# Second dense layer: seven block products for a pair of tiles in place of eight, and the layer unrolled by pairs

**Profile.** The page is one execution under the profiler, slowest core; times in us unless marked ns, Lnnn a source line. Parts: engine busy times, 40 slices in busy tenths (PEclk is TensorE's granted clock), DMA queues, the critical chain, the costliest instruction groups (busy, mean ns, idle before and its releaser), DMA issues.

```text
span 868.3 us, 13401 instructions
## 1 busy us (share of the span) xinstructions
PE 855.3 (99%) x4966; PEld 755.7 (87%) x4966; DVE 492.5 (57%) x1036; ACT 317.6 (37%) x572; POOL 257.3 (30%) x371
## 2 busy tenths in 40 slices
PE   8999999999999999999999999999999999999998
PEld 7899999999888888888888889999998888888886
DVE  7766666666548865433443344344757655656664
ACT  6656566565432223222322222232243323232322
POOL 5656656565569992000000000000600000000000
PEclk9999999999999999999999999999999999999999
DMA  8665757564403322000000000000210000000000
GB/s 148 149 139 124 162 126 157 131 151 97 118 25 103 112 89 62 1 1 0 1 1 1 0 1 1 1 1 1 89 57 13 12 25 25 24 24 24 13 24 36
DMA packets 86359, 49.27 MB, mean 57 GB/s; under 512 B 65056, under 2 KB 73248, under 8 KB 86304
## 3 DMA queue, kind: packets, MB, share of 16 engines
q1 hardware_dynamic: 83760, 47.94, 22.8%
q10 hardware_dynamic: 2544, 0.59, 0.4%
HBM read 27.28 MB, written 4.72 MB: 37 GB/s over the span
## 4 chain that ended last, share of the span: by engine, by line
PE 89%; DVE 7%; issue 2%; ACT 1%; POOL 0%; POOLq 0%; ACTq 0%
PE ps_h L1265 8%; PE ps_h L1267 8%; PE ps_h L1266 8%; PE ps_y L1280 7%; PE ps_y L1282 7%; PE ps_y L1281 7%; PE ps_v L631 7%; PE ps_hid L1541 4%; PE ps_r L1570 4%; PE ps_s L546 4%; PE ps_hid L1543 4%; PE ps_hid L1542 4%; PE ps_r L1572 4%; PE ps_r L1571 4%; DVE spent L948 3%
## 5 line engine op out<-in xcount | busy, mean ns | idle before, releaser
L1384 DVE TENSOR_TENSOR xT<-xT 128x512 f32<-128x512 f32 (+1 forms) x80 | 60.3, 754 | 133.7 <-ACT xT L1340 133.7
L1265 PE MATMUL ps_h<-x_hi,win 128*128 128x512 f32 (+1 forms) x320 | 117.7, 368 | 0.0
L1267 PE MATMUL ps_h<-x_hi,win 128*128 128x512 f32 (+1 forms) x320 | 117.5, 367 | 0.0
L1282 PE MATMUL ps_y<-g_hi,wout 128*128 128x512 f32 (+1 forms) x320 | 117.5, 367 | 0.0
L1281 PE MATMUL ps_y<-g_lo,wout 128*128 128x512 f32 (+1 forms) x320 | 117.5, 367 | 0.0
L1266 PE MATMUL ps_h<-x_lo,win 128*128 128x512 f32 (+1 forms) x320 | 117.5, 367 | 0.0
L1280 PE MATMUL ps_y<-g_hi,wout 128*128 128x512 f32 (+1 forms) x320 | 117.4, 367 | 0.0
L631 PE MATMUL ps_v<-v_raw,pT 128*128 128x65 f32 (+1 forms) x960 | 107.6, 254 | 1.2 <-DVE t_loc L1046 1.2
L631 PEld LDWEIGHTS ps_v<-v_raw,pT 128*128 128x128 f32 (+1 forms) x960 | 101.3, 173 | 6.9 <-issue 4.7
L948 DVE CUSTOM_DVE_ANT_0 spent<-ps_s,mask 128x576 f32<-128x576 f32 (+4 forms) x160 | 81.6, 539 | 42.4 <-PE ps_s L546 41.6
L767 ACT ACTIVATE pT<-ps_x 128x512 f32<-128x512 f32 (+3 forms) x128 | 64.1, 501 | 94.5 <-PE ps_x L613 93.6
(11 more groups left out here) (164 smaller groups left out, 1685.7 us busy)
## 6 DMA issues: line engine op xcount, KB each, us to landing
stacked<-cut SPq DMA_DIRECT2D x56, 288.0 KB, 5.2
out<-res SPq DMA_DIRECT2D x18, 256.0 KB, 2.0
v_raw<-in_v SPq DMA_DIRECT2D x32, 128.0 KB, 3.2
stage<-in_moe_w_in SPq DMA_DIRECT2D x16, 256.0 KB, 2.7
stage<-in_moe_w_out SPq DMA_DIRECT2D x16, 256.0 KB, 2.6
k_raw<-in_k SPq DMA_DIRECT2D x28, 128.0 KB, 2.5
q_raw<-in_q SPq DMA_DIRECT2D x28, 128.0 KB, 3.6
stage<-in_moe_w_in SPq DMA_DIRECT2D x4, 512.0 KB, 3.8
```

Of the source, the lines that this page charges most:

```text
L1265: pe.matmul(out, hi, x_hi[:, k, 0:n], start=(k == 0), stop=False)
L1267: ins = pe.matmul(out, lo, x_hi[:, k, 0:n], start=False, stop=(k == KT - 1))
L1282: ins = pe.matmul(out, wout[:, f, LO, w], g_hi[:, r, 0:n], start=False, stop=(f == FT - 1))
L1384: dve.tensor_tensor(r, r, r, ALU.mult).then_inc(square_done, 1)
```

**Timings so far.**

| what | value |
|---|---|
| median of 3 runs | 870.47 us (870.35 to 870.52) |
| the profiled execution | 870.0 us, its span 868.3 us |
| PE busy | 855.3 us, 99% of the span |
| DVE, ACT, POOL busy | 492.5, 317.6, 257.3 us |
| granted clock | 1.00 throughout |
| chain that ended last | PE 89%, DVE 7%, issue 2%, ACT 1% |
| stretch 780 to 800 us: PE, DVE, ACT, POOL busy | 20.00, 12.96, 6.62, 1.16 us |

**Reference program.**

```python
# attention (heads 8, dim 64, B 4, S 576) gives x of 2304 x 512, then two layers:
def moe(x, w_in, w_out, s, b):          # w_in 512 x 2048, w_out 2048 x 512
    r = np.maximum(x @ w_in, 0.0)
    return (s * (r * r) + b) @ w_out

def moe2(x, w_in, w_out, g_ln):         # w_in 512 x 1024, w_out 1024 x 512
    h = x @ w_in                        # the product that the change is about
    e = np.exp(h - h.max(-1, keepdims=True))
    solu = h * (e / (e.sum(-1, keepdims=True) + 1e-9))
    mu = solu.mean(-1, keepdims=True)
    var = ((solu - mu) ** 2).mean(-1, keepdims=True)
    return ((solu - mu) / np.sqrt(var + 1e-6) * g_ln) @ w_out
```

**Patch.** The rows of a pair of tiles a, b and the inner 512 are taken as a 2 x 2 matrix A of blocks, the weights as a 2 x 2 matrix B of blocks of 256 x 512. The hidden product of the pair is formed from seven block products (six matmuls each) in Winograd's order. POOL makes four sums of the input blocks (S1 to S4) and their low parts; four differences of the weight blocks (T1 to T4) are made once. DVE joins the products in four additions per pair, ACT copies two of them to SBUF. The matmuls that add to a joined product go on in the same PSUM bank. The layer's loops are gone; the order is written out by pairs, and the softmax work of two tiles is interleaved. The weights are cut by ACT, DVE and POOL in other steps than before, and the input of the layer's first pair earlier. Cut to its core:

```diff
 def tensor(pe):
-    def program(t, par):
-        hidden_ready(t)
-        hidden(t, par, 0, range(KT))
-        hidden(t, par, 1, range(KT // 2))
-        if within(t, -1):
-            turn(t - 1, 1 - par)
-        hidden(t, par, 1, range(KT // 2, KT))
-        if within(t, -1):
-            output(t - 1, 1 - par, range(FT))
+    def product(p, out, first, b_of, adds=False):
+        y = y_of[p % 2]
+        for i in range(HALF):
+            hi, lo = y[:, HI, first + i, :], y[:, LO, first + i, :]
+            b_hi, b_lo = b_of(i, HI), b_of(i, LO)
+            pe.matmul(out, hi, b_hi, start=(i == 0 and not adds), stop=False, skip_group_check=adds)
+            pe.matmul(out, hi, b_lo, start=False, stop=False, skip_group_check=adds)
+            ins = pe.matmul(out, lo, b_hi, start=False, stop=(i == HALF - 1), skip_group_check=adds)
+        return ins
+    def upper_tile(p):
+        pe.wait_ge(y_lo_done, RAW * (p + 1))
...
+        need(pe, solu_done, 2 * p - 1)
+        product(p, C11, A11, plain(B11)).then_inc(first_done, 1)
+    def sums_product(p):
+        pe.wait_ge(s_lo_done, p + 1)
...
+        product(p, C12, S2, crossed(T2)).then_inc(product_done, 1)
+    def lower_products(p):
...
+        need(pe, solu_done, 2 * p)
+        product(p, C21, S3, crossed(T3)).then_inc(product_done, 1)
+    def shared_product(p):
...
+        product(p, C22, S1, crossed(T1)).then_inc(product_done, 1)
+    def upper_ends(p):
+        pe.wait_ge(first_kept, p + 1)
+        product(p, C11, A12, plain(B21), adds=True)
+    def lower_ends(p):
+        pe.wait_ge(joined, JOINS * p + 3)
+        product(p, C12, S4, plain(B22), adds=True).then_inc(hid_done, 1)
+        pe.wait_ge(joined_kept, p + 1)
+        product(p, C21, A22, crossed(T4), adds=True).then_inc(hid_done, 1)
+    def program(p):
+        a, b = 2 * p - 2, 2 * p - 1
+        upper_tile(p)
+        turn(a)
+        sums_product(p)
+        lower_products(p)
+        turn(b)
+        shared_product(p)
+        upper_ends(p)
+        lower_ends(p)
+        output(a, range(FT))
+        if p < PAIRS - 1:
+            output(b, range(FT))
+    def last_outputs():
+        b, c, d = TILES - 3, TILES - 2, TILES - 1
+        output(b, range(FT - 3))
+        turn(c)
+        output(b, range(FT - 3, FT))
+        output(c, range(2))
+        turn(d)
+        output(c, range(2, FT))
+        output(d, range(FT))
 def vector(dve):
+    def join_first(p):
+        dve.wait_ge(product_done, PRODUCTS * p + 1)
+        dve.wait_ge(first_kept, p + 1)
+        dve.tensor_tensor(U2[:, :], C12, P1[:, :], ALU.add).then_inc(joined, 1)
+    def join_second(p):
+        dve.wait_ge(product_done, PRODUCTS * p + 2)
+        dve.wait_ge(joined, JOINS * p + 1)
+        dve.tensor_tensor(C21, C21, U2[:, :], ALU.add).then_inc(joined, 1)
+    def join_shared(p):
+        dve.wait_ge(product_done, PRODUCTS * p + 3)
+        dve.tensor_tensor(C12, C22, U2[:, :], ALU.add).then_inc(joined, 1)
+        dve.wait_ge(joined_kept, p + 1)
+        dve.tensor_tensor(C22, C22, U3[:, :], ALU.add).then_inc(joined, 1)
...
+        for p in range(2, PAIRS):
+            a, b = 2 * p - 2, 2 * p - 1
+            turned_low(a, 0)
+            turned_low(a, 1)
+            join_first(p)
+            join_second(p)
+            turned_low(b, 0)
+            join_shared(p)
+            turned_low(b, 1)
+            for step in (maximum, multiply, spread_of, normalise):
+                step(2 * p)
+                step(2 * p + 1)
 def scalar(act):
+        for p in range(2, PAIRS):
+            a, b = 2 * p - 2, 2 * p - 1
+            keep_first(p)
+            turned_high(a)
+            keep_joined(p)
+            turned_high(b)
+            if p + 1 < PAIRS:
+                round_y(p + 1)
+                round_sums(p + 1)
+            exponentials(2 * p)
+            exponentials(2 * p + 1)
+            copy_result(a)
...
 def gpsimd(pool):
+    def sum_rows(p):
...
+        pool.tensor_tensor(summed[:, 0:2, :], block(b, 0), block(b, 1), ALU.add).then_inc(sum_made, 1)
+        pool.tensor_tensor(summed[:, 4:6, :], block(a, 0), block(b, 0), ALU.subtract).then_inc(sum_made, 1)
+        pool.wait_ge(sum_made, n + 1)
+        pool.tensor_tensor(summed[:, 2:4, :], summed[:, 0:2, :], block(a, 0), ALU.subtract).then_inc(sum_made, 1)
+        pool.wait_ge(sum_made, n + 3)
+        pool.tensor_tensor(summed[:, 6:8, :], block(a, 1), summed[:, 2:4, :], ALU.subtract).then_inc(sum_made, 1)
+    def prepare(p):
+        sum_rows(p)
+        cut_lows(pool, p)
+        cut_sums(p)
+    cut_sums(0)
+    scale_vout(range(STAGED))
+    prepare(1)
+    cut_vout(range(STAGED))
+    scale_vout(range(STAGED, FT - 2))
+    sum_rows(2)
+    power(0)
+    scale_vout(range(FT - 2, FT))
+    cut_vout(range(STAGED, FT - 2))
+    power(1)
+    cut_vout(range(FT - 2, FT))
+    cut_lows(pool, 2)
+    cut_sums(2)
+    for p in range(1, PAIRS):
+        if 2 < p + 1 < PAIRS:
+            prepare(p + 1)
+        power(2 * p)
+        power(2 * p + 1)
```

More of the change, by code:

```diff
@@ L59, in vin @@
     def vin(self, k):
-        at = 2 * (k % 2)
-        return self.rows[:, at:at + 2, :].rearrange("p two f -> p (two f)")
+        at = 2 * (k // 2)
+        return self.rows[:, at:at + 2, :]
     def load_win(self, sp, f):
@@ L1197, in sync @@
         sp.wait_ge(wout_cut, FT)
[L1198 to L1210, removed]
+        stage.load_vin(sp, 2)
     def gpsimd(pool):
@@ L1430, in solu_mlp @@
     TILES = TOKENS // P
+    PAIRS = TILES // 2
     NH = FF // 512
-    assert DM == 512 and NH == 2 and TILES % 2 == 0
+    HALF = KT // 2
+    assert DM == 512 and NH == 2 and HALF == 2 and TILES % 2 == 0 and PAIRS > 3
     def sb(name, shape, dt=F32):
@@ L1447, in solu_mlp @@
-    nT_hi, nT_lo = (sb(f"nT_{x}", [P, FT, P], F32R) for x in ("hi", "lo"))
-    spare_hi, spare_lo = (sb(f"nT_spare_{x}", [P, FT, P], F32R) for x in ("hi", "lo"))
+    A11, A12, A22, S1, S2, S3, S4 = (HALF * n for n in range(7))
+    BLOCKS = HALF * 7
+    summed = sb("summed", [P, 8, P])
+    P1, U2 = sb("P1", [P, 512]), sb("U2", [P, 512])
+    y_next = sb("y_next", [P, 2, BLOCKS, P], F32R)
+    U3 = sb("U3", [P, 512])
+    nT = [sb(f"nT{s}", [P, 2, FT, P], F32R) for s in range(2)]
+    t_cut = sb("t_cut", [P, HALF, 2, 2, 2, 512], F32R)
@@ L1449, in solu_mlp, with columns @@
+    y_first = sb("y_first", [P, 2, BLOCKS, P], F32R)
+    small = sb("small", [P, 512])
+    SMALL = 32
+    def columns(at, n):
+        return [small[:, s * SMALL + at:s * SMALL + at + n] for s in range(2)]
+    neg_max, esum, inv, inv2, var, rstd, factor = (columns(n, 1) for n in range(7))
+    moments, all_stats = columns(8, 2), columns(16, 6 * NH)
+    stats = [c.rearrange("p (h n) -> p h n", h=NH) for c in all_stats]
     expo = [sb(f"expo{s}", [P, FF]) for s in range(2)]
     res = [sb(f"res{s}", [P, DM]) for s in range(2)]
-    neg_max = [sb(f"neg_max{s}", [P, 1]) for s in range(2)]
@@ L1452, in solu_mlp @@
[L1452 to L1457, removed]
-    minus_half = stage.minus_half
-    rstd = sb("rstd", [P, 1])
-    factor = sb("factor", [P, 1])
+    minus_half = stage.minus_half
+    y_of = [y_first, y_next]
+    flat = win[:, :, :, :].rearrange("p f two n -> p (f two n)")
+    B_WORDS, VOUT = 3 * 512, 6
+    b_cut = [[flat[:, (2 * i + part) * B_WORDS:(2 * i + part + 1) * B_WORDS].rearrange("p (b n) -> p b n", n=512)
+              for part in range(2)] for i in range(HALF)]
@@ new lines, in solu_mlp @@
+    vout_hi, vout_lo = (win[:, VOUT + part * FT // 2:VOUT + (part + 1) * FT // 2, :, :]
+                        .rearrange("p f two n -> p (f two) n") for part in range(2))
+    B_FREED = [(3 * (i + 1)) - 1 for i in range(HALF)]
+    SUMS_FREED = 6
+    ln_gain, gain_landed, vout_landed = stage.ln_gain, stage.gain_landed, stage.vout_landed
+    STAGED = 4
+    HI, LO = range(2)
+    B11, B21, B22 = range(3)
+    TOP, BOTTOM = range(2)
+    T1, T3, T4, T2 = (TOP, 0), (TOP, 1), (BOTTOM, 0), (BOTTOM, 1)
@@ L1463, in solu_mlp @@
     ps_r = [ctx.enter_context(nc.psum_tensor(f"ps_r{s}", [P, DM], F32)) for s in range(2)]
+    C11, C12 = (ps_h[0][:, n * 512:(n + 1) * 512] for n in range(NH))
+    C21, C22 = (ps_h[1][:, n * 512:(n + 1) * 512] for n in range(NH))
     built = sem("built3")
[L1466 to L1469, removed]
+    b_hi_done, b_lo_done = sem("b_hi_done"), sem("b_lo_done")
+    t_made, t_hi_done = sem("t_made"), sem("t_hi_done")
+    crossed_cut, vout_cut = stage.crossed_cut, stage.vout_cut
+    vout_scaled, vout_hi_done = sem("vout_scaled"), sem("vout_hi_done")
+    sum_made = sem("sum_made")
+    y_hi_done, s_hi_done = sem("y_hi_done"), sem("s_hi_done")
+    y_lo_done, s_lo_done = sem("y_lo_done"), sem("s_lo_done")
+    first_done, product_done, joined = sem("first_done"), sem("product_done"), sem("joined")
+    first_kept, joined_kept = sem("first_kept"), sem("joined_kept")
     hid_done = sem("hid_done")
@@ L1483, in solu_mlp @@
     stored = [sem(f"stored{s}") for s in range(2)]
[L1485 to L1499, removed]
```

(239 more changed lines are left out.)

358 lines of the change are left out of this document (150 added, 208 removed).

**Forecast.** The prediction took PE to bound the second layer and summed 870.5 - 12.1 - 0.9 + 0.5 + 0.8 + 1.2 = 860.0 us. It named 859.9 us, with a range of 857.7 to 863.6.

**Effect.** The edit saved 0.78% of the run time.

The kernel with the change takes 863.6 us (863.52 to 863.93, 4 runs) against 870.47 us (870.35 to 870.52): a ratio of 0.9922, with a 95% interval from 0.9905 to 0.9939. It is faster by 6.9 us. The prediction was 859.9 us; the measured time lies at the very edge of its range, and the gain is two thirds of what was forecast.

A forecast was written before the change was run, and what follows sets the result against it.

The forecast's parts named there:

- 1.35 was forecast: Second layer, hidden product: 42 matmuls instead of 48 remove 6 x 0.225 = 1.35 us per pair, 12.1 us in nine pairs.
- The 0.9 us that PE waited where the layers meet would go: Where the layers meet: most of PE's 0.9 us wait may go, since the first layer's copies are awaited later.
- Joins, sums and copies lie beside PE's path: Each pair: DVE's four joins, some 0.69 us each, and POOL's work, about 6.9 us, lie on engines other than PE.
- The allowance of 0.1 us a pair for the third join: Each pair: the third join comes just in time for PE; 0.1 us allowed per pair, 0.8 us in all.
- Softmax of two tiles takes 10.7 us and PE comes later: Each pair: interleaved softmax takes 10.7 us; PE has about 13.6 us of other work first, except in the last pair.
- In the last pair, where 0.5 us was allowed: Last pair: PE has only 10.2 us of other work against 10.7 us of softmax, so 0.5 us is lost.
- In the first two pairs 1.2 us of waits: First two pairs: POOL and DVE also cut output weights and copy the first layer's result; 1.2 us of waits allowed.
- The prediction's strongest way to the other side: Each pair: joins and longer softmax make DVE the bound, PE waits over 1.4 us; about 872 us, no separate chance given.

**Why the prediction was right in direction and size per pair, and wrong at the joint of the layers.**

The kernel went from 870.47 to 863.6 us. The main cause is the one that was forecast: PE sets the time of the second layer, and a pair of tiles needs 90 matmuls of 512 columns instead of 96. Two tiles took 23.58 us before, and a pair takes 713.67 - 691.45 = 22.22 us after. That is 1.36 us a pair where 1.35 was forecast, 12.2 us in nine pairs. The unrolling has no part in it, since the first tiles of the kernel before were written out too and took the same (transposes at 661.90 and 685.48 us) as two tiles of its loop (768.02 and 791.60).

- **The 0.9 us that PE waited where the layers meet would go.** Right as a step: PE goes from the last block of the first layer (a matmul at 646.44 us) straight to the second layer (646.61), and at its second entry too (661.41 and 661.58). Other waits took its place.
- **Joins, sums and copies lie beside PE's path.** Right in the steady pairs. The joins took 0.68 to 0.70 us each as estimated. The allowance of 0.1 us a pair for the third join was not needed: 90 x 0.2267 + 2 x 0.93 = 22.26 us is PE's own work, and 22.22 was measured.
- **Softmax of two tiles takes 10.7 us and PE comes later.** It took 11.1 us in the last pair and 11.8 in the pair from 700.27 us, where the last two instructions of the second tile ran beside POOL's sums and took 0.54 and 1.19 us, not 0.16 and 0.81. Both are within what PE had to do. In the last pair, where 0.5 us was allowed, PE lost under 0.1: its last matmul ahead of the transposes started at 843.36 us and the transposes at 843.65.
- **In the first two pairs 1.2 us of waits.** This is the step that failed. From the second product of the first pair to the transposes of tile 2, 42.4 us went by for 35.9 us of PE's work, and another 1.1 us was lost just ahead of it, where PE waited for POOL's cut of the first pair's sums: 7.5 us in all, 6.3 more than allowed. The allowance was a flat one with no duration behind it, and it left out that an instruction of the softmax can stand behind the weights in POOL's queue.

The cause of most of that loss is the preparation of the output weights, which the change put on POOL and ACT ahead of the softmax work of the first tiles; before, ACT and DVE did it, and POOL had only the power of each tile. The variance of tile 0 was ready at 665.17 us, and its power of 0.56 us started at 670.22, behind scalings of weights that waited for a load and behind four sums. PE stood still for 3.6 us. With that preparation cut to 16 of 512 columns, and the order unchanged, the kernel took 858.5 us, and the loss of 6.4 us fell to 0.6. The 1.1 us ahead of it stayed in every kernel that was tried with the first pair prepared as in the change.

Order alone gives most of it back. With the power of tile 0 moved ahead on POOL the kernel took 861.91 us, with that of tile 1 too 860.62, and with ACT's copy of the first turned tile moved ahead as well 859.52 us, within half a us of the forecast 859.9, though the forecast had reached it by other sums. These moves gained a third to a half of what was expected (1.7 for 4.6 us with the first, 3.0 for 6.1 with two, 1.1 for 2.3 by the third), because PE's wait moved on to the next turned or normalised tile: with all three DVE was busy 16.9 of the 18 us from 670 to 688 us. The prediction's strongest way to the other side was that DVE becomes the bound in every pair. It comes near that only at the joint; in a later pair of the changed kernel DVE is busy 16.3 of 22.22 us, and PE does not wait.

The lower clock was not forecast. After the wait of 3.6 us the granted clock was 0.50, that is 1.2 GHz, and matmuls started 0.43 us apart instead of 0.23, until about 677.3 us. The Trainium skill, "TensorE: Matmul & The Clock Gate", Part 1, says that the clock follows how busy the array has been recently; the trace agrees, and with 15 matmuls put into the wait the clock stayed at 1.00. It is a small part of the miss all the same: that kernel took 863.09 us, 0.5 less, and by its trace 0.9 less at the joint, because DVE was waited for anyway.

The terms as measured: the kernel before lost more at its joint than its recorded waits, 0.4 us ahead of the second layer's first matmul (647.07 us) and, from there to its first transposes (661.90), 14.8 us for 42 x 0.2267 + 24 x 0.173 = 13.7 us of work, 1.5 us in all where 0.9 was forecast to go. So 870.5 - 12.2 - 1.5 + 7.5 = 864.3 us. Of the 0.7 us left over, 0.3 is that the medians differ by 6.9 us and the two traced spans by 6.6; the rest was not traced. The allowances of 0.8 us for the third join and 0.5 for the last pair, hardly used, hid 1.2 us of the miss. (The prediction's sum gives 860.0 us, and it names 859.9.)

The time came out at the edge of the range because the joint of the layers was priced by a flat allowance, although it is the one stretch in which POOL and ACT got the preparation of the output weights beside the pairs' new work.

**What to carry to other kernels.**

When work is moved off the bound engine, the steady state can be summed from durations, but the place where two stages meet has to be walked through queue by queue: on an engine that works in order, a 0.56 us instruction behind weight preparation left PE waiting for 3.6 us. Put what the bound engine waits for next ahead of all preparation, on every helper engine, and expect each such move to gain only up to the next engine that has no slack. A fall of the clock after an idle stretch is worth a look in the trace, but its price is what is left after the next wait, here 0.5 to 0.9 us of the 2.5 us that the slow matmuls lost.

**What the runs showed of the hardware that was not expected.**

POOL can hold DVE up, depending on where the operands lie. DVE's squaring of 384 columns, both inputs in SBUF, takes 0.55 us alone and took 2.46 us beside POOL's subtraction of 1024 columns, ending 0.4 us after it; DVE's additions with an input in PSUM took 0.69 to 0.70 us beside POOL's scalings and sums, and 0.68 to 0.70 in the last pair, with POOL idle.

```profile
646.99 2.46 DVE L1373 TENSOR_TENSOR xT<-xT 128x384 f32<-128x384 f32 x1 [0.60 <-ACT xT L1331]
...
651.39 0.69 DVE L1916 TENSOR_TENSOR U<-ps_hid,P 128x512 f32<-128x512 f32 x1
```

```profile
646.67 2.38 POOL L1587 TENSOR_TENSOR y_first<-summed,y_first 128x1024 fp32r<-128x1024 f32 x1 [10.15 <-ACT y_first L1804]
649.02 3.52 POOL L1599 TENSOR_SCALAR stage<-stage,ln_gain 128x512 f32<-128x512 f32 x4
```

The Trainium skill, "SBUF — State Buffer", Who interferes with whom, says that a DVE instruction with two inputs in SBUF shares an interface with GpSimd's reads and that the later one waits until the other is through; these rows agree. It is also the larger part of why rounding the first pair's inputs one block earlier on ACT, on top of the two moved powers, made things worse. POOL's cut then met the squaring ahead of DVE's cut of the pair's low parts, and the squaring took 2.47 us. The low parts came 3.7 us later, 1.9 of it by the squaring and 1.1 by ACT, which came later to the first layer's block; with PE waiting 3.2 us for them the kernel took 863.62 us instead of 860.62.
